# Attention in front of two mixture layers: scores by packs in small tiles, slots on partitions, written-out order and eleven weight places

**Profile.** One profiled execution on the slowest core, in us unless ns is written; L12 is line 12 of the kernel. 1 busy time (PEld: TensorE's weight loads), 2 busy tenths in 40 slices (PEclk: granted clock), 3 DMA queues, 4 the chain that ended last, 5 costly groups with the idle time before them and its releaser, 6 DMA issues.

```text
span 479.2 us, 9111 instructions
## 1 busy us (share of the span) xinstructions
PE 412.4 (86%) x3296; PEld 309.1 (64%) x3296; DVE 297.0 (62%) x421; ACT 221.0 (46%) x366; POOL 97.0 (20%) x316
## 2 busy tenths in 40 slices
PE   3679889898688778977742999999999999999997
PEld 1457657656566634354420888888888888888885
DVE  2539576746834725340047688888888888888851
ACT  1423542543432321040025566676676766666651
POOL 0006201200210210000014133333333333333310
PEclk9986599699978978989895899999999999999999
DMA  8998940933399606999604765676666666666651
GB/s 309 374 425 315 361 167 32 340 122 131 105 426 429 252 41 201 417 429 429 282 0 165 200 209 197 223 238 222 230 226 218 221 219 219 222 228 220 240 202 49
DMA packets 39964, 114.24 MB, mean 238 GB/s; under 512 B 4224, under 2 KB 23296, under 8 KB 36608
## 3 DMA queue, kind: packets, MB, share of 16 engines
q1 hardware_dynamic: 39936, 113.86, 64.0%
HBM read 85.53 MB, written 28.31 MB: 238 GB/s over the span
## 4 chain that ended last, share of the span: by engine, by line
PE 51%; issue 32%; DMA 8%; POOL 4%; DVE 2%; ACT 1%; SPq 1%; POOLq 0%
PE ps L778 14%; PE ps L779 14%; PE ps L782 14%; DMA arena<-w 6%; POOL arena L364 4%; PE ps L767 3%; PE ps L707 3%; DMA gl<-g_ln 2%; PE ps L751 1%; PE ps L734 1%; DMA kbuf<-u_dram 1%; DVE qbuf L1224 1%; DVE vbuf L1215 1%; ACT kbuf L928 1%; DVE st L1206 0%
## 5 line engine op out<-in xcount | busy, mean ns | idle before, releaser
L778 PE MATMUL ps<-wo_hi,u_hi 128*128 128x512 f32 x288 | 113.3, 393 | 3.8 <-ACT u_hi L921 3.8
L779 PE MATMUL ps<-wo_lo,u_hi 128*128 128x512 f32 x288 | 113.0, 392 | 0.0
L782 PE MATMUL ps<-wo_hi,u_lo 128*128 128x512 f32 x288 | 71.1, 389 | 0.0
L778 PEld LDWEIGHTS ps<-wo_hi,u_hi 128*128 128x128 f32 x288 | 54.7, 190 | 15.9 <-ACT u_hi L921 4.5
L1206 DVE TENSOR_REDUCE st<-ps 128x1 f32<-128x1024 f32 x36 | 44.0, 1221 | 30.3 <-PE ps L767 30.3
L779 PEld LDWEIGHTS ps<-wo_lo,u_hi 128*128 128x128 f32 x288 | 54.7, 190 | 11.4
L782 PEld LDWEIGHTS ps<-wo_hi,u_lo 128*128 128x128 f32 x288 | 54.1, 188 | 11.2
L928 ACT ACTIVATE kbuf<-ps,st 128x1024 f32<-128x1024 f32 x36 | 40.2, 1116 | 35.9 <-DVE st L1206 35.9
L934 ACT ACTIVATE vbuf<-vbuf,st 128x1024 f32<-128x1024 f32 x36 | 41.5, 1153 | 25.3 <-POOL st L394 25.3
L1215 DVE SCALAR_TENSOR_TENSOR vbuf<-ps,kbuf 128x1024 f32<-128x1024 f32 x36 | 44.1, 1224 | 9.0 <-ACT kbuf L928 5.6
L1224 DVE STREAM_TRANSPOSE qbuf<-vbuf 128x1024 f32<-128x1024 f32 x36 | 44.8, 1245 | 2.9 <-DVE vbuf L1215 0.2
(11 more groups left out here) (147 smaller groups left out, 553.6 us busy)
## 6 DMA issues: line engine op xcount, KB each, us to landing
u_dram<-qbuf SPq DMA_DIRECT2D x36, 512.0 KB, 2.7
wslots<-w SPq DMA_DIRECT2D x7, 2048.0 KB, 17.5
kbuf<-u_dram SPq DMA_DIRECT2D x96, 128.0 KB, 2.7
kbuf<-k SPq DMA_DIRECT2D x8, 1152.0 KB, 7.2
vbuf<-v SPq DMA_DIRECT2D x4, 2304.0 KB, 10.7
qbuf<-q SPq DMA_DIRECT2D x4, 2304.0 KB, 9.4
out<-qbuf SPq DMA_DIRECT2D x36, 256.0 KB, 2.3
arena<-w SPq DMA_DIRECT2D x3, 2048.0 KB, 16.5
```

The source lines that it names most:

```text
L778: nc.tensor.matmul(ps[:, bank, :], u_hi[buf][:, fc, :], wo_hi[:, fc, :], start=fc == 0, stop=False)
L779: nc.tensor.matmul(ps[:, bank, :], u_hi[buf][:, fc, :], wo_lo[:, fc, :], start=False, stop=False)
L782: last = nc.tensor.matmul(ps[:, bank, :], u_lo[buf][:, fc, :], wo_hi[:, fc, :], start=False, stop=fc == FC - 1)
```

**Old kernel.**

- median of 3 executions: 476.1 us
- profiled execution, its span: 479.2 us
- PE (TensorE) busy, PEld (weight load) busy: 412.4 us, 309.1 us
- DVE (VectorE) busy: 297.0 us
- ACT (ScalarE) busy: 221.0 us
- POOL (GpSimd) busy: 97.0 us
- read from HBM, written: 85.53 MB, 28.31 MB
- instructions: 9111

**Computes.**

```python
def sm_attn(qq, kk, vv):
    s = scale * np.matmul(qq, kk.transpose(0, 1, 3, 2))
    a = np.exp(s - np.max(s, axis=-1, keepdims=True))
    a = a / (np.sum(a, axis=-1, keepdims=True) + 1e-09)
    return np.matmul(a, vv)
# q, k, v: (8 batches, 8 heads, 576, 64); p: (8, 8, 32 packs, 64)
p_packed = sm_attn(p, k, v)                 # stage A: 32 packs look at 576 keys
attn = sm_attn(q, p_packed, p_packed)       # stage B: 576 queries look at 32 packs
x = attn as (4608 tokens, 512)
# soft mixture, 8 experts x 4 slots; phi (512, 32), w1 (8, 512, 1024), w2 (8, 1024, 512)
logits = x @ phi
d = softmax of logits over the tokens; slot_input = d.T @ x
slot_out[e] = relu(slot_input[e] @ w1[e]) @ w2[e]
c = softmax of logits over the 32 slots; x = c @ slot_out
# last layer; w_in (512, 1024), w_out (1024, 512)
h = x @ w_in
solu = h * softmax(h)
out = layer_norm(solu) * g_ln @ w_out       # (4608, 512)
```

**Change tried.** All of attention is written anew, and parts of the other two stretches:

- The first scores (`sa`) no longer use packs in a block-diagonal operand (128 rows by 64 columns for a pair of heads). Each head has its own 64x32 operand, eight of them for a stretch of 288 keys, each on its own part of the rows and columns.
- The second scores (`sb`) have the packs on partitions, also with 64x32 operands, and are then turned to tokens on partitions (`ts`, 18 transposes a round). Before, queries were the operand and the scores came out with tokens on partitions (64 columns a matmul).
- The first softmax is divided out on the 128x256 result (`po`), not on the four 128x576 exponentials.
- The logits (`lg`) have the slots of four 32-token blocks on 128 partitions. The maximum over tokens is one reduction, one small matmul (`mx`) and a reduction of four values; the bias and the sum of the exponential (`de`) come from the ACT instruction; turns of 32x32 blocks bring the logits and the exponentials to tokens on partitions.
- The loop over rounds is gone. Each engine has a written-out order in which pieces of three rounds are mixed. The orders of the engines differ.
- The 16 weight pieces have eleven places. w_in and w_out take places of pieces already used, and w_out comes in only after the first expert matmuls. Its sum over rows is a reduction on DVE and one matmul, where it was eight matmuls.
- In the last stretch, the first three tiles are turned by TensorE from SBUF to PSUM and don't go to DRAM. The 33 others go on as before, and `project` is the same three matmuls for each chunk.

```diff
-        flat_arena = arena[:, :, :].rearrange("p a n -> p (a n)")
-        w_slot = [wslots[:, n, :] for n in range(3)] + [x[:, 0:4096] for x in (kbuf, vbuf, qbuf)] + \
-                 [flat_arena[:, 0:4096], flat_arena[:, 4096:8192]]
-        W_PLACE = list(range(8)) + [0, 1, 2, 3, 4, 5, 7, 0]
+        places = [wslots[:, n, :] for n in range(5)] + [x[:, 0:4096] for x in (kbuf, vbuf, pack, qbuf, stat, attn2)]
+        W_PLACE = list(range(8)) + [8, 9, 10, 1, 2, 4, 5, 6]
...
+                wait(sp, sb_psum, 3 * i)
+                sp.dma_start(qbuf[:, :], q[i]).then_inc(q_in, 16)
             load_packs(0)
             load_k(0)
             load_v(0)
+            sp.dma_start(phi_sb, phi).then_inc(phi_in, 16)
+            load_q(0)
             load_packs(1)
             load_k(1)
+            load_v(1)
             load_weights(0)
+            load_q(1)
+            load_packs(2)
+            load_k(2)
+            load_v(2)
             load_weights(1)
+            load_q(2)
             load_weights(2)
+            load_packs(3)
+            load_k(3)
+            load_v(3)
             load_weights(3)
+            load_q(3)
             load_weights(4)
+            sp.dma_start(gl, g_ln).then_inc(g_in, 16)
+            sp.wait_ge(sa_psum, 2 * ROUNDS)
+            load_weights(5)
+            sp.wait_ge(pk_psum, ROUNDS)
             load_weights(6)
+            load_weights(7)
+            sp.wait_ge(sb_psum, 3 * ROUNDS)
+            load_weights(8)
+            sp.wait_ge(lg_psum, ROUNDS)
+            load_weights(9)
             sp.wait_ge(u_psum, ROUNDS)
+            load_weights(10)
+            sp.wait_ge(w_used, 1)
+            sp.dma_start(wslots[:, 0, :], w_out).then_inc(wout_in, 16)
+            sp.wait_ge(w_used, 2)
+            load_weights(11)
+            sp.wait_ge(w_used, 3)
+            load_weights(12)
+            sp.wait_ge(w_used, 4)
+            sp.dma_start(wslots[:, 3, :], w_in).then_inc(win_in, 16)
+            sp.wait_ge(w_used, 5)
+            load_weights(13)
+            sp.wait_ge(w_used, 6)
+            load_weights(14)
+            sp.wait_ge(w_used, 7)
+            load_weights(15)
...
+            def sa(i, b):
+                pe.wait_ge(k_in[b], 16 * i + 16)
+                if b == 0:
+                    pe.wait_ge(p_ready, i + 1)
+                    wait(pe, ppT_ready, i)
+                else:
+                    pe.wait_ge(a_exp, 4 * i + 2)
                 for n in range(2):
+                    for a in range(PAIRS):
+                        for x in range(2):
+                            last = nc.tensor.matmul(ps[32 * a:32 * a + 32, 2 * x + n, 0:SEQ // 2],
...
+            def sb(j, r, readers=()):
+                pe.wait_ge(ppT_ready, j + 1)
+                pe.wait_ge(q_in, 16 * j + 16)
+                freed(readers)
+                for b, t0, n in tile_parts(r):
+                    c = t0 - 3 * P * r
+                    for a in range(PAIRS):
+                        for x in range(2):
+                            last = nc.tensor.matmul(ps[32 * a:32 * a + 32, 4 + x, c:c + n],
+                                                    ppT[64 * x:64 * x + 64, b * P + a * PACKS:b * P + (a + 1) * PACKS],
+                                                    q_t[64 * x:64 * x + 64, a, t0:t0 + n], start=True, stop=True)
+                last.then_inc(sb_psum, 1)
+            def ts(j, r, readers=()):
+                pe.wait_ge(sb_done, 3 * j + r + 1)
+                freed(readers)
+                for t in range(3):
                     for x in range(2):
...
+            def lg(j, readers=()):
+                pe.wait_ge(tb_done, 3 * j + 3)
+                pe.wait_ge(pphi_ready, j + 1)
+                freed(readers)
+                by_tile = attnT.rearrange("p x (t c) -> p x t c", c=P)
+                for b in range(2):
+                    for x in range(2):
+                        for r in range(G4):
+                            t0, t1 = ((0, 5) if r < 2 else (0, 4)) if b == 0 else ((5, RT) if r < 2 else (4, RT))
+                            last = nc.tensor.matmul(
+                                ps[32 * r:32 * r + 32, 6, 32 * t0:32 * t1].rearrange("p (t c) -> p t c", c=32),
+                                pphi[:, x, b * SLOTS:(b + 1) * SLOTS], by_tile[:, x, t0:t1, 32 * r:32 * r + 32],
+                                start=x == 0, stop=x == 1)
+                last.then_inc(lg_psum, 1)
+            def mx(j, readers=()):
+                pe.wait_ge(lm_ready, j + 1)
+                freed(readers)
...
+            lg(0, (read_su(0, 2),))
+            sb(1, 0)
+            sa(2, 0)
+            mx(0)
+            ph(1, (read_sb(1, 0),))
+            ts(1, 0, (read_exp(0), read_logits(0), read_max(0)))
+            sb(1, 1, (read_ph(1),))
+            sa(2, 1)
+            sb(1, 2, (read_sb(1, 1),))
+            ts(1, 1, (read_su(1, 0),))
+            tc(0, 0, (read_sb(1, 2),))
+            ga(0)
+            ts(1, 2, (read_su(1, 1),))
+            ta(2, 0, (read_u(0), read_tc(0, 0)))
+            tu(0, (read_ta(2, 0),))
+            tc(0, 1)
+            ta(2, 1)
+            sl(0, (read_tc(0, 1),))
+            ta(2, 2)
+            tb(1, 0, (read_slot(0),))
+            pk(2, 0)
+            tb(1, 1, (read_tb(1, 0),))
+            pk(2, 1)
+            tb(1, 2, (read_tb(1, 1),))
+            tp(2)
+            lg(1, (read_su(1, 2),))
...
                     last.then_inc(w_used, 1)
                     if gg == 0 and kc > 0:
                         turn_o(kc - 1)
+                    if kc == 1 and gg == 0:
+                        pe.wait_ge(w_summed, 1)
+                        nc.tensor.matmul(ps[:, 6, :], ones, w_sum, start=True, stop=True).then_inc(colsum, 1)
             turn_o(KC - 1)
             add_g(KC - 1)
...
+            def hidden_chunks(x):
+                pe.wait_ge(c_cur_ready, x + 1)
+                by_chunk = gmat[:, :].rearrange("p (a q e) -> p q a e", a=GB, q=FC)
+                for f in range(2):
+                    last = nc.tensor.matmul(ps[:, 2 * (x % 3) + f, :], c_cur[x % 2][:, :],
+                                            by_chunk[:, 4 * f:4 * f + 4, :, :], start=True, stop=True)
+                last.then_inc(hh_psum, 1)
+            def turn_u(x):
+                pe.wait_ge(u_ready, x + 1)
+                for fc in range(FC):
+                    last = nc.tensor.transpose(ps[:, 2 * (x % 3) + fc // 4, (fc % 4) * P:(fc % 4 + 1) * P],
+                                               u_sb[x % 2][:, fc * P:(fc + 1) * P], ident[:, :])
+                last.then_inc(uT_psum, 1)
...
+            def se(j, r):
+                act.wait_ge(sb_psum, 3 * j + r + 1)
+                nc.scalar.activation(sT[:, :, 3 * r * P:3 * (r + 1) * P], ps[:, 4:6, 0:3 * P], ACT.Copy)\
+                  .then_inc(sb_done, 1)
...
+            def de(j):
+                act.wait_ge(nm_ready, j + 1)
+                nc.scalar.activation(dT, ps[:, 6, 0:RT * SLOTS], ACT.Exp, bias=nm[:, j + 1:j + 2],
+                                     accum_out=dsum[:, j:j + 1]).then_inc(d_exp, 1)
...
+            def ma(i, b, x):
+                u = 2 * b + x
+                dve.wait_ge(sa_psum, 2 * i + b + 1)
+                nc.vector.tensor_reduce(nmax[:, u:u + 1], ps[:, 2 * x:2 * x + 2, 0:SEQ // 2], AX.XY, ALU.max, negate=True)\
+                  .then_inc(a_max, 1)
+            def po(i):
+                dve.wait_ge(a_exp, 4 * i + 4)
+                link(nc.vector.tensor_scalar(rs, esum, TINY, None, ALU.add))
+                link(nc.vector.reciprocal(rs, rs))
+                dve.wait_ge(pk_psum, i + 1)
+                nc.vector.tensor_tensor(pp[i % 2].rearrange("p (b x c) -> p b x c", b=2, c=HD),
+                                        ps[:, 0:2, 0:P].rearrange("p b (x c) -> p b x c", c=HD),
+                                        rs.rearrange("p (b x) -> p b x", b=2).unsqueeze(3).to_broadcast([P, 2, 2, HD]),
+                                        ALU.mult).then_inc(pp_ready, 1)
...
+            def lm(j):
+                dve.wait_ge(lg_psum, j + 1)
+                link(nc.vector.reduce_max(lmax, ps[:, 6, 0:RT * SLOTS], axis=AX.X))
+                nc.vector.tensor_scalar(lmax4, quadrant, lmax, None, ALU.mult).then_inc(lm_ready, 1)
+            def mi(j):
+                dve.wait_ge(mx_psum, j + 1)
+                link(nc.vector.tensor_reduce(nm_pair, ps[:, 7, 0:G4], AX.X, ALU.max, negate=True))
+                nc.vector.tensor_tensor(nm[:, j + 1:j + 2], nm[:, j:j + 1], nm_pair, ALU.min).then_inc(nm_ready, 1)
+            def dt(j):
+                dve.wait_ge(d_exp, j + 1)
+                nc.vector.transpose(d_tok.rearrange("p t s -> p (t s)"), dT).then_inc(d_ready, 1)
...
+            def lt(j):
+                dve.wait_ge(lg_psum, j + 1)
+                nc.vector.transpose(c_sb.rearrange("p t s -> p (t s)"), ps[:, 6, 0:RT * SLOTS]).then_inc(logit_ready, 1)
...
+            def low_turned(x):
+                dve.wait_ge(hi_ready, x + 1)
```

(104 more changed lines are left out.)

1356 lines of the change are left out of this document (668 added, 688 removed).

**Estimate beforehand.** PE's order was taken to bound attention, weight bytes the expert stretch, and PE the last stretch. The sum was 476 - 33 (attention) - 9 (expert stretch) - 7 (passage), or 427 us; likeliest 428 us, range 402 to 456 us.

**Effect.** The kernel now needs 7.4% less time.

The new kernel takes 440.88 us (median of four executions, 439.97 to 441.69) against 476.06 us of the kernel before on the same chip: a ratio of 0.9263 with a 95% interval of 0.9241 to 0.9284, or 35.2 us less. Times in this document are medians of all executions, while the ratios leave out the slower of two states (executions over 1.5% above the fastest of the same kernel).

A forecast was written before the change was run, and what follows sets the result against it.

The forecast's parts named there:

- Scores in small tiles: Attention: if small tiles work side by side, both scores together fall to about 6 us of PE time a round.
- The strongest way to the other side: Attention scores: small tiles don't overlap, engine orders block each other; round 42 us, kernel 482 us; chance of slower 0.10.
- The round: Attention: a round falls from 38.7 us to 28 to 32 us, with three rounds to fill the waits.
- the term of 33 us: Attention: about 33 us less over four rounds.
- with a similar start and end: Attention: its start and end stay similar, beside about 33 us less over four rounds.
- the term of 9 us: Expert stretch: with eleven places two fewer weight pieces come in there, about 5 us each, a gain of about 9 us.
- bytes set the stretch: Expert stretch: bytes set it, as the chain waits 26.8 us for a weight piece while DMA runs at 428 GB/s.
- costs little: Expert stretch: the w_out chain through POOL, DVE and ACT moves in but ends about with the weights; no size given.
- the term of 7 us: Passage to the last stretch: PE's turn replaces block turn, spill and regrouping, about 7 us less.
- The 3.5 us of a last wait: Passage to the last stretch: the regrouping's last wait alone was 3.5 us, in support of about 7 us less.
- The last stretch: Last stretch: 212 us with PE busy for 211; its matmuls stay, so it neither gains nor loses.
- PE's order, with short waits: Attention before the change: PE's order, with short waits for DVE, sets the 38.7 us round; PE busy 34.2, DVE 26.2.

**Why the prediction was right, and where its sum was off.**

**The direction and the range held.** The forecast was 428 us with a range of 402 to 456 us; the kernel took 440.9 us, where it had taken 476.1 us. So the gain was 35.2 us where 48 us had been put. The terms of the sum were 33 us for attention, 9 us for the expert stretch and 7 us for the passage to the last stretch. By the two traces they were 28.6, 5.5 and 5.6 us, 39.7 us together, which is 4.5 us more than the medians give, since the profiled execution before was a long one.

**The main cause of the outcome** is that attention became 28.6 us shorter. TensorE has 108.5 us of work there in place of 152.1 us and VectorE 75.9 in place of 109.5 us, and pieces of three rounds stand mixed in each engine's order, so that hand-offs of one round are filled by another. The smaller work was not enough by itself: the same pieces sorted for two rounds in flight took 475.6 us, against 476.9 us of the kernel before on the same chip, with an attention of 191.3 us where it had been 189.9 us. With one round in flight they took 522.8 us. In the order with two rounds, three hand-offs inside a round kept TensorE waiting for 21.0 us, where they keep it for 2.5 us in the new order. That order was coarse, however; how far a finer order of two rounds would come was not tried.

**Scores in small tiles: right.** The prediction had both scores fall from 15.1 to about 6 us of TensorE time a round, if the tiles work side by side. They take 6.8 us (27.1 us in four rounds), where they took 15.7. The Trainium skill states that tiles work independently (page "TensorEngine Tiling (Array Packing)", section "Key Properties"), and the trace agrees: at full granted clock 32 matmuls of small tiles with 288 columns take 1.20 us, where 8 matmuls of 128x64 operands with 288 columns took 1.19 us. The strongest way to the other side, tiles that don't overlap and a kernel of 482 us, is thereby out.

**The round: right.** The prediction had 28 to 32 us in place of 38.7. The second scores of the four rounds start at 34.4, 65.7, 96.2 and 127.1 us, periods of 31.4, 30.5 and 30.9 us. Before they started at 30.3, 74.5, 113.1 and 152.6 us, periods of 44.2, 38.7 and 39.5 us.

**Attention as a whole: the term of 33 us was too large by 4.4 us.** It was four rounds at about 8 us less each, "with a similar start and end". The three periods gave 29.6 us, more than three times 8, since the first one had been long before. The start took 4.1 us back (34.4 us to the first second scores, where it was 30.3), and the end, from the last round's second scores on, gave only 3.1 us (34.2 us in place of 37.3). The step that failed is the similar start. The new order has VectorE scale phi in front of its first maximum, and phi lands at 15.9 us; so that maximum starts at 16.1 us though the scores had been done at 9.5 us. With the scaling of phi moved behind the first four maxima and nothing else, the second scores started at 28.6 us, attention ended 5.5 us earlier and the kernel took 434.7 us. With that, attention's gain would have been 34 us, close to the forecast. That the order of the load list and of one engine's own list have to fit was in the diff, and the prediction didn't read it.

**The expert stretch: the term of 9 us was too large by 3.5 us.** The step that was mis-sized is that bytes set the stretch and that the chain "waits 26.8 us" for a weight piece. The 26.8 us were the way of one load through the chain; TensorE worked for 18.9 us of them on earlier pieces. In the whole stretch it was idle for 10.5 of 54.8 us, and only 3.3 us of that ended with a weight piece. So no saving of bytes could give more than a few microseconds before TensorE's own matmuls and hand-offs set the time. The stretch went from 54.8 to 49.3 us, of which TensorE is busy for 43.4 us, and with the last five pieces not loaded at all it took 48.4 us. What then stands in the way are chains of nearly one length: with TensorE's matmuls moved together it waited 2.8 us for a row sum of w_out on VectorE, and with that moved too, 2.6 us for w_in, while the low part of w_out held up the passage behind the stretch. That the loads still matter was seen from the other side: with three pieces loaded later TensorE waited 11.5 us for w_in behind them, and the kernel took 14 us more. The remark that the w_out work "costs little" was right only because TensorE's chain was as long.

**The passage: the term of 7 us was about right** (5.6 us). The first project matmul comes 8.3 us behind the last gmat matmul, where it came 18.9 us behind it, 10.6 us less. But the fourth tile still goes out to DRAM and back, and TensorE waits for it: the first tiles follow each other in up to 9.4 us, where the steady last stretch has 5.9 us a tile. With the first three tiles back on the way through DRAM the kernel took 444.6 us, 3.7 us more by the medians and 5.8 us more by the profiled spans. The 3.5 us of a last wait from which the 7 us were argued did not go away either; the tile that waits is another.

**The last stretch** is unchanged, as predicted: a tile every 5.9 us in both.

**Which engine sets attention**: for the kernel before the prediction said "PE's order, with short waits". After the change no engine is full: 10.0 us more of VectorE work cost 2.5 us of attention, 9.1 us more of ScalarE work 3.0 us, and repeated scores on TensorE, 14.9 us of them, 6.2 us. The chain still goes mostly through TensorE, but it is idle for a third of attention.

**What to carry to other kernels.**

When several engines pass pieces on to each other, smaller pieces and the order that mixes the rounds have to be planned as one change: the smaller pieces here gave nothing in a coarse order of two rounds (475.6 us) and 35 us in the finer order of three (440.9 us). Follow the first microseconds of a written-out order in the chain of waits; a small constant that is needed late, and waited for early, cost 6 us of 441. Before counting a gain in bytes, set the engine's own waits beside the chain: a load stood in it with 26.8 us, and TensorE waited for weight pieces for 3.3 us. Then look for the next chain; this stretch had several of nearly one length, and each that was shortened passed the end on to another, or to the passage behind it.

**What the runs showed that I had not expected.**

Adding TensorE work made other TensorE work faster. With both scores issued twice, the granted clock of attention rose from 0.85 to 0.91, the mean of a 288-column matmul went from 576 to 480 ns, and of 14.9 us of added matmuls only 8.8 us showed as busy time. In the other direction, with one round in flight the same matmuls took 136.9 us in place of 108.5 us at a granted clock of 0.67.

TensorE has gaps inside groups of matmuls that wait for nothing: 8.6 us in the packed product, 2.6 us in the small product with phi and 0.7 us in the logits, which the profile puts down to issue; before, with a loop, the whole of attention had 1.4 us of them. They stand at fixed places of TensorE's own instructions. Counted in the trace (weight loads, matmuls, and the few others recorded), these seven gaps come behind instruction 450, 961, 1217, 1986, 2241, 2497 and 3009: each distance is a multiple of 256, within one. With phi scaled later the same seven places have the gaps, though the first comes 8 us earlier in time. With the scores issued twice other instructions stand there, and the gaps are behind 962, 1473, 2753, 3521, 3778 and 4033, again multiples of 256 apart. The one gap of the kernel before comes behind instruction 449. So the gaps belong to every 256th instruction and not to what is computed there; 7 of the 15 such places in attention have one. The Trainium skill says (page "Runtime: NRT & Kernel Launch", section "Instruction fetch mechanics") that a long program is streamed in blocks of 256 instructions and that this is mostly hidden. The spacing agrees with that page, and in attention not all of it was hidden, 11.9 us of TensorE's 52.8 us of idle time. That these gaps are such refills is argued from the spacing; no run here changed the fetch itself, nor why some places have a gap and others none. With the weight loads moved behind attention's own the gaps of the packed product were 10.5 us, where they were 10.6 us.

A reduction over the outer of two axes (`p d c`, 128x4096 to 128x512) took 7.3 to 7.5 us on VectorE, where two other operations over the same 4,096 elements took 4.4 us.
